# Narrower and more numerous filler products at TensorE's start, and VectorE's second part of a look-ahead batch put off once instead of three times

**Trace summary.** One profiled execution on the slowest core, in us unless ns is written; L12 is line 12 of the kernel. 1 busy time (PEld: TensorE's weight loads), 2 busy tenths in 40 slices (PEclk: granted clock), 3 DMA queues, 4 the chain that ended last, 5 costly groups with the idle time before them and its releaser, 6 DMA issues.

```text
span 832.3 us, 16244 instructions
## 1 busy us (share of the span) xinstructions
PE 824.1 (99%) x6355; PEld 687.4 (83%) x6355; DVE 383.6 (46%) x639; ACT 368.8 (44%) x677; POOL 317.8 (38%) x397
## 2 busy tenths in 40 slices
PE   8999999999999999999999999999999999999998
PEld 7998887888888888888888888888888888888886
DVE  7754535544544444452111344455444456444445
ACT  4643233343334334333443454466454456444543
POOL 6878537535453532220962410037800057100000
PEclk9999999999999999999999999999999999999999
DMA  8563534645554565541135044433464334444401
GB/s 256 185 211 99 143 117 141 192 143 173 163 173 149 159 188 181 146 155 54 38 98 187 20 158 145 152 137 115 150 225 152 135 132 169 134 153 142 144 20 76
DMA packets 65741, 118.77 MB, mean 143 GB/s; under 512 B 8161, under 2 KB 38242, under 8 KB 65666
## 3 DMA queue, kind: packets, MB, share of 16 engines
q1 hardware_dynamic: 65328, 117.62, 44.2%
q10 hardware_dynamic: 338, 0.12, 0.1%
HBM read 88.02 MB, written 21.63 MB: 132 GB/s over the span
## 4 chain that ended last, share of the span: by engine, by line
PE 99%; DVE 1%; issue 0%; POOL 0%; POOLq 0%; DVEq 0%
PE h L1836 24%; PE acc L1864 24%; PE h L1911 20%; PE acc L1986 12%; PE pair L1986 8%; PE a_bank L1986 4%; PE pair L1753 1%; PE pair L1724 1%; PE a_bank L1667 1%; PE a_bank L1766 1%; PE pair L1667 0%; PE pair L1766 0%; PE acc L1658 0%; PE a_bank L1690 0%; PE pair L1658 0%
## 5 line engine op out<-in xcount | busy, mean ns | idle before, releaser
L1836 PE MATMUL h<-xs,win_hi 128*128 128x512 f32 (+1 forms) x636 | 172.8, 374 | 0.0
L1509 DVE TENSOR_TENSOR g_lo<-h,g_hi 128x512 fp32r<-128x512 f32 (+1 forms) x106 | 67.9, 640 | 214.6 <-ACT g_hi L1129 214.5
L1572 DVE TENSOR_TENSOR xs_raw<-xs_raw,h 128x512 f32<-128x512 f32 x120 | 79.8, 685 | 133.8 <-PE h L1911 132.2
L1836 PEld LDWEIGHTS h<-xs,win_hi 128*128 128x128 f32 x636 | 112.8, 188 | 20.9
L1129 ACT ACTIVATE g_hi<-h 128x512 fp32r<-128x512 f32 (+1 forms) x106 | 59.1, 558 | 124.1 <-PE acc L1864 123.3
L1125 ACT ACTIVATE h<-h 128x512 f32<-128x512 f32 (+1 forms) x106 | 57.5, 543 | 96.6 <-PE h L1836 96.6
L850 POOL TENSOR_TENSOR arena<-arena 112x512 f32<-112x512 f32 x40 | 53.1, 1349 | 113.2 <-DMA arena<-in_rk 107.2
L1864 PE MATMUL acc<-g_hi,wout_hi 128*128 128x512 f32 (+1 forms) x318 | 85.0, 369 | 0.2 <-issue 0.2
L1864 PE MATMUL acc<-g_hi,wout_lo 128*128 128x512 f32 (+1 forms) x318 | 84.9, 369 | 0.0
L1864 PE MATMUL acc<-g_lo,wout_hi 128*128 128x512 f32 (+1 forms) x318 | 84.8, 369 | 0.0
L1243 ACT ACTIVATE xs_raw<-h 128x512 f32<-128x512 f32 x82 | 49.0, 598 | 79.3 <-PE h L1911 77.0
(11 more groups left out here) (215 smaller groups left out, 1431.6 us busy)
## 6 DMA issues: line engine op xcount, KB each, us to landing
win_lo<-park SPq DMA_DIRECT2D x48, 384.0 KB, 3.3
park<-mid SPq DMA_DIRECT2D x43, 384.0 KB, 2.9
win_hi<-park SPq DMA_DIRECT2D x8, 1152.0 KB, 5.4
arena<-in_rk SPq DMA_DIRECT2D x46, 192.0 KB, 3.5
wout_hi<-park SPq DMA_DIRECT2D x7, 1152.0 KB, 5.4
mid<-in_wts SPq DMA_DIRECT2D x16, 384.0 KB, 7.3
win_hi<-park SPq DMA_DIRECT2D x8, 768.0 KB, 6.9
xs<-xt SPq DMA_DIRECT2D x118, 48.0 KB, 2.0
```

The source lines that it names most:

```text
L1509: dve.tensor_tensor(g_lo[:, g % 2, cols], h_cols(g), f32(g_hi[:, g % 2, cols]), ALU.subtract).then_inc(glo_done, 1)
L1572: dve.tensor_tensor(to, to, bank, op).then_inc(read, 1)
L1836: ins = pe.matmul(hb, w[:, f, kd, :], x_part(lo, par, kd)[:, c0:c1], start=i + kd == 0, stop=i == 2 and kd == KD - 1)
```

**Timings so far.**

| | before |
|---|---|
| median of 3 runs, us | 833.99 (833.17 to 835.11) |
| profiled execution, its own time, us | 834.07 |
| its span in the trace, us | 832.3 |
| TensorE busy, us (share) | 824.1 (99%) |
| VectorE / ScalarE / GpSimd busy, share | 46% / 44% / 38% |
| TensorE's share of the chain that ended last | 99% |
| DMA, mean GB/s | 143 |

**Reference program.**

```python
# B, H, S, D = 4, 8, 768, 48;  d_model 384, d_ff 2048
def _attn_ref(r, k, v, w, u):
    state = zeros(B, H, D, D)
    for t in range(S):
        kt, vt, rt = k[:, :, t], v[:, :, t], r[:, :, t]
        cur = einsum('bhd,bhe->bhde', u[None] * kt, vt)
        y[:, :, t] = einsum('bhd,bhde->bhe', rt, state + cur)
        state = w[None, :, :, None] * state + einsum('bhd,bhe->bhde', kt, vt)
    return y
...
    x = attn_out.transpose(0, 2, 1, 3).reshape(B * S, H * D)
    x = _moe_ref(x, w_in, w_out)      # h = x @ w_in;  g = h * sigmoid(1.702 h);  g @ w_out
    return _moe2_ref(x, w_in2, w_out2)  # h * tanh(softplus(h)) as the gate
```

**Modification.** Each group of fillers has 13 products in place of 4: the first of a group still takes all 128 columns of `mask`, the other twelve take its last 16. The stationary operand stays the 128x128 `ident`. VectorE's `later_rest(n + 1)` used to be put off behind the next `split_g` for n = 4, 5 and 6 (all in the first tile); it is now put off for n = 5 alone, and for n = 4 and n = 6 it follows `x_lo_part(n)` at once.

```diff
-WARM = (4, 4)
+WARM = (13, 13)
+NARROW = 16
...
-                    if ahead and not (t == 0 and s < 2 * HALF):
+                    if ahead and n != B + 1:
                         later_rest(n + 1)
-                if t == 0 and s - 1 in BURST[0] and B <= BURST[0][s - 1] and s - 1 < 2 * HALF:
-                    later_rest(BURST[0][s - 1] + 1)
+                if t == 0 and BURST[0].get(s - 1) == B + 1:
+                    later_rest(B + 2)
...
             def keep_warm(bank, count):
 
-                for _ in range(count):
-                    pe.matmul(bank[:, TT - P:TT], ident, mask, start=True, stop=True)
+                for n in range(count):
+                    cols = P if n == 0 else NARROW
+                    pe.matmul(bank[:, TT - cols:TT], ident, mask[:, P - cols:P], start=True, stop=True)
```

**Forecast.** TensorE was taken to bound the kernel nearly everywhere; the terms -0.2 + 0.1 + 0.2 came to about nothing, giving 834.1 us, range 832.6 to 836.6 (faster 0.15, within 0.2% 0.62, slower 0.23).

**Effect.** New time over old: 1.0088, so slower.

| | before | after |
|---|---|---|
| median of 4 runs, us | 834.28 (833.17 to 835.11) | 841.90 (841.18 to 842.18) |
| ratio, 95% interval | | 1.0088 (1.0075 to 1.0101) |
| profiled execution, its own time / its span, us | 834.07 / 832.3 | 842.18 / 840.4 |
| TensorE busy, us | 824.1 | 832.3 |

The kernel lost 7.6 us. In the profiled executions TensorE's busy time grew by 8.2 us, about as much as the span (8.1 us): the lost time is not idle time, it is filled.

A forecast was written before the change was run, and what follows sets the result against it.

The forecast's parts named there:

- the price of a narrow filler: Start fillers: 24 narrow records guessed at 0.05 us each, so the group's length stays about the same.
- the bad case: Start fillers: narrow records at 0.1 us each, the two groups costing 1 to 2 us; time 836.5 us.
- First group on the path, second only filling a wait: Start: first group (2.01 us) nearly on the path; second, as long, only fills TensorE's wait for VectorE's decay.
- shorter groups give back at most some 0.2 us: Start: if narrow records are quicker, little returns, since ScalarE could leave 6.48 us by little.
- The clock: Start: fewer filler columns could delay the step at 11.91 us from 0.20 to 0.11 us spacing, by some microseconds.
- VectorE's order: Where TensorE idles 1.02 us in 45: reordering wins part of that, or delays one split, costing about 0.5 us.

**Why the prediction was wrong.**

**The cause.** The kernel became 7.6 us slower because each of the two filler groups at the start grew from 8 records to 26 and from 2.01 to 5.66 us: 2 x 3.65 = 7.3 us, by which the first scores started later (15.23 for 7.92 us). The new fillers alone gave 842.21 us (ratio 1.0094, 1.0073 to 1.0116), the whole loss. A narrow filler is not cheaper, because it still loads 128 stationary columns, every 0.21 us; with the stationary operand cut to 16 columns too, the same number of fillers gave 834.65 us, no change against the 834.51 us of the kernel before. (Cutting the stationary columns also cuts the partitions written from 128 to 16, and no run parts the two; the loads are what shortened, from 333 to 103 ns, and they went from 0.21 to 0.027 us apart.)

**The step that failed: the price of a narrow filler.** The prediction put a narrow record at 0.05 us, called that a guess, said that no row showed the cost, and concluded that the length of a group would stay about the same; it kept 0.1 us as the bad case. It was 0.21 us, the same as a wide one, so 24 x (0.21 - 0.05) = 3.8 us a group were missing from the sum. (At 0.1 us the sum makes it 24 x 0.1 + 2 x 0.21 - 8 x 0.21 = 1.1 us a group and 2.3 for both, a little over the 1 to 2 us that the prediction gave.) The trace before held the row that says so, the timeline's loads in the first group:

```profile
2.03 1.78 PEld L1658 LDWEIGHTS pair<-arena 128*128 128x128 f32 x8 [2.03 <-POOL arena L810]
...
5.91 1.78 PEld L1658 LDWEIGHTS acc<-arena 128*128 128x128 f32 x8 [0.36 <-issue]
```

Eight loads fill 1.78 of the 2.01 us: (1.78 - 0.33) / 7 = 0.21 us from one to the next, as far apart as the products. So the loads alone account for the old spacing, and the change left them as they were. That fewer moving columns do not bring the records closer together was then measured: with four fillers a group, three of them narrow, the first group still took 1.82 us and the kernel 834.51, as before. The 0.19 us that it lost, for the 112 columns cut from its last record, come to 0.21 us for 128 moving columns: the two streams, loads and moving columns, were about equally full, and the change cut only one.

The Trainium skill, "TensorE: Matmul & The Clock Gate", section "LDWEIGHTS (loading the stationary operand)", says that the time of a load goes with the stationary columns and gives columns / 1.2 in ns. The traces agree with the rule (0.027 us from one load to the next with 16 columns, 0.21 us with 128). By its figure 128 columns would take an estimated 107 ns; here the float32 loads of 128 columns come 0.21 us apart at the start, and the measurement decides.

**First group on the path, second only filling a wait: the wait was already full.** The prediction took the second group as free because VectorE's decay released the scores. A filler is free only as long as it ends before what is waited for. Before the change it had next to no room left: the decay's second piece ended at 7.15 + 0.69 = 7.84 us, and the scores started at 7.92, 2.01 us behind the group's start, just as the selector did behind the first group, where nothing but the fillers was waited for.

```profile
5.91 2.08 PE L1658 MATMUL acc<-arena 128*128 128x128 f32 x8
...
7.15 0.69 DVE L1369 TENSOR_TENSOR arena<-arena 112x512 f32<-112x512 f32 x1 [0.16 <-ACT arena L1157]
```

So whatever the second group grew by had to show in whole. In the kernel after, the decay that the scores need was done at about 11.5 us and the second group held TensorE until 15.23. That shorter groups give back at most some 0.2 us was right: with the stationary operand cut the selector started 0.53 us earlier (3.51 for 4.04) and the scores 0.24 us earlier (7.68 for 7.92), since ScalarE's reversed copy then waits for VectorE's decay table; no gain could be measured (834.65 for 834.51 us).

**The clock.** The prediction feared that narrow fillers would keep the slow rate longer. The rate did rise later in the kernel after, at 20.3 us for 11.9, but the scores had moved by 7.31 of those 8.4 us; what remains is about 1 us, at half rate. Up to the first `up` the delay is 7.58 us, so the clock and the waits in between account for no more than 0.3 us of it. A much later rise was seen once, and it cost some 2 us: with the new fillers alone the profiled execution started its scores at 15.22 us too, but the rate rose only at about 25.9, and the first `up` began at 27.91, 2.25 us later than in the kernel after. Fewer moving columns are not shown to be the reason: with the stationary operand cut as well, 24 of 26 records a group were as narrow and the rate rose at 11.8 us. What sets the moment of the rise stays open.

**VectorE's order.** Forecast: between a small gain and a cost of about 0.5 us. With `later_rest` put off once instead of three times and the fillers left as they were, the kernel took 833.63 us, ratio 0.9986 (0.9976 to 0.9995). It did no harm; whether the 0.9 us is a gain of TensorE's waits stays open, because the profiled execution shows none of it.

**What else stays open.** The profiled execution of the kernel after is 8.1 us longer than that of before, 7.58 of it by the first `up`. Another 0.4 us is a wait of the second tile's first `up` for a transfer of its input (`xs<-xt`), which is not there before. The profiled execution with the new fillers alone does not show this wait either, so its cause stays open.

**What to carry to other kernels.**

A product here has two streams, the stationary columns it loads and the moving columns it takes, and cutting one of two equally long ones did not bring the products closer together. So before pricing a narrower product, read the load rows beside the product rows, and where they are equally full, expect that making only one narrower saves next to nothing (0.19 us a group here) and that making more of them costs in full. Fillers in front of a wait are free only while they end before it; a count that grows past that point is added to the path in whole, once for each group. A cost that the sum hangs on and that one more row would show should not be guessed.

**What the runs showed of the hardware.**

- A 128x128 float32 load is about as dear as 128 moving columns of a float32 product: 0.21 us a record each at the slow rate (loads of the fillers 0.21 us apart whatever the moving columns; 112 moving columns fewer in the last record end a group 0.19 us earlier). Records of 16 stationary and 16 moving columns come 0.027 us apart, so no floor of a product near 0.05 us shows at this size.
- Loads and products of successive fillers overlap: eight records took 2.01 us, not the 8 x 2 x 0.21 = 3.4 us of the two in turn.
- The start runs at half of the later rate (products of the second scores 0.21 us apart, 0.11 behind the step), which fits the lower of TensorE's two levels, 1.2 and 2.4 GHz; the granted clock in the windows reads 1.00 throughout, so this is read off the spacing. The rise came in no kernel during the fillers, although TensorE was busy without a gap from 2.03 to 7.92 us before and from 2.04 to 15.23 us after. It came at 11.9 us before, at 11.8 with the stationary operand cut, at 20.3 after, and at about 25.9 in the profiled execution of the new fillers alone. Longer filling did not bring it earlier.
